# The attention's stores of y issued by ScalarE instead of SyncE, in a fused attention and two-network kernel

### What is the reference?

```python
def _attn_ref(r, k, v, w, u):
    B, H, S, D = r.shape                       # 4, 8, 768, 48
    state = np.zeros((B, H, D, D), dtype=np.float32)
    y = np.zeros_like(r)
    for t in range(S):
        kt, vt, rt = (k[:, :, t], v[:, :, t], r[:, :, t])
        cur = np.einsum('bhd,bhe->bhde', u[None] * kt, vt)
        y[:, :, t] = np.einsum('bhd,bhde->bhe', rt, state + cur)
        state = w[None, :, :, None] * state + np.einsum('bhd,bhe->bhde', kt, vt)
    return y

def reference(**inputs):
    ...
    x = attn_out.transpose(0, 2, 1, 3).reshape(B, S, H * D)
    x = _moe_ref(x=x, **moe_kwargs)      # relu, normalised half, mix over tokens, gate, project
    return _moe2_ref(x=x, **moe2_kwargs) # relu, conv of 3 taps, sigmoid gate, project
```

### What does the change do?

The function that stores y of an item moves, unchanged but for the engine that waits and issues, from SyncE's program to ScalarE's. In ScalarE's period n it stands behind the scaling of level 4 of item n-1, so ahead of the scaling of level 2 of item n; the copy of y that it stores stands one instruction further ahead. SyncE's period n now begins with the load of r and k, which waits for y of item n-2 to be finished by TensorE.

```diff
@@ SyncE
-        def store(n):
-            h, b = n % HP, n // HP
-            sp.wait_ge(y_ready, n + 1)
-            for par in range(2):
-                rows = slice((2 * h + par) * D, (2 * h + par + 1) * D)
-                sp.dma_start(y_d[rows, b * S:(b + 1) * S], y[own(par), n % 2, :]).then_inc(y_stored[n % 2], 16)
...
         for n in range(ITEMS + 2):
-            if n >= 2:
-                store(n - 2)
             if 2 <= n and n + 2 < ITEMS:
                 load_rk(n + 2)
@@ ScalarE
+        def store(n):
+            h, b = n % HP, n // HP
+            act.wait_ge(y_ready, n + 1)
+            for par in range(2):
+                rows = slice((2 * h + par) * D, (2 * h + par + 1) * D)
+                act.dma_start(y_d[rows, b * S:(b + 1) * S], y[own(par), n % 2, :]).then_inc(y_stored[n % 2], 16)
...
                 copy_y(n - 2)
             if before:
                 scale_r(n - 1, 4)
+            if n >= 2:
+                store(n - 2)
             if this:
                 scale_r(n, 2)
                 high_part(2 * n + 1)
```

### Where does the old version spend its time?

One profiled execution on the slowest core, in us unless ns is written; L12 is line 12 of the kernel. 1 busy time (PEld: TensorE's weight loads), 2 busy tenths in 40 slices (PEclk: granted clock), 3 DMA queues, 4 the chain that ended last, 5 costly groups with the idle time before them and its releaser, 6 DMA issues.

```text
span 736.1 us, 22095 instructions
## 1 busy us (share of the span) xinstructions
PE 644.3 (88%) x9348; PEld 621.6 (84%) x9348; DVE 420.1 (57%) x870; ACT 332.6 (45%) x659; POOL 219.7 (30%) x205
## 2 busy tenths in 40 slices
PE   3678786876678798999998999999999999899997
PEld 3677676876678787999987999997899998799997
DVE  3665565556655365138867226887324977612885
ACT  3344444444443253137574117665214756312765
POOL 3433233322332013113324212442221432312233
PEclk9565866557656699999999999999999999999999
DMA  9544455636551130000030000003000001000001
GB/s 221 159 124 112 135 144 160 175 110 165 134 140 47 36 103 1 1 1 1 1 109 21 0 0 0 0 0 128 0 0 0 0 0 64 0 0 0 0 0 65
DMA packets 19209, 43.38 MB, mean 59 GB/s; under 512 B 2816, under 2 KB 10112, under 8 KB 19136
## 3 DMA queue, kind: packets, MB, share of 16 engines
q1 hardware_dynamic: 19136, 42.30, 20.6%
HBM read 32.85 MB, written 9.44 MB: 57 GB/s over the span
## 4 chain that ended last, share of the span: by engine, by line
issue 45%; POOL 18%; POOLq 0%; PE 0%; ACT 0%
POOL gated L1004 14%; POOL vn L999 4%; PE acc L643 0%; POOLq L1003 0%; POOLq L998 0%; ACT work L747 0%; POOLq L996 0%; POOLq L995 0%; POOLq L994 0%; POOLq L1016 0%
## 5 line engine op out<-in xcount | busy, mean ns | idle before, releaser
L1004 POOL TENSOR_TENSOR gated<-work,gated 128x383 fp32r<-128x383 f32 (+1 forms) x96 | 110.1, 1161 | 257.5 <-ACT gated L747 257.5
L637 PE MATMUL prod<-xT,wr 128*128 128x384 f32 x864 | 158.1, 336 | 11.3 <-ACT hidden L744 11.3
L637 PEld LDWEIGHTS prod<-xT,wr 128*128 128x128 f32 x864 | 150.3, 188 | 14.2 <-ACT hidden L744 13.8
L416 PE MATMUL fine_ps<-rk 48*64 48x32 f32 x3840 | 104.7, 257 | 39.9 <-issue 32.5
L416 PEld LDWEIGHTS fine_ps<-rk 48*64 48x64 f32 x3840 | 96.6, 179 | 44.0 <-issue 37.2
L643 PE MATMUL acc<-wr,gated 128*128 128x384 f32 x576 | 105.6, 336 | 3.5 <-POOL gated L1004 3.5
L643 PEld LDWEIGHTS acc<-wr,gated 128*128 128x128 f32 x576 | 100.0, 188 | 5.7 <-POOL gated L1004 5.7
L637 PE MATMUL prod<-wr,vn 128*128 128x384 f32 x576 | 103.0, 335 | 1.8 <-ACT hidden L744 1.8
L637 PEld LDWEIGHTS prod<-wr,vn 128*128 128x128 f32 x576 | 99.9, 188 | 3.1 <-ACT hidden L744 3.1
L747 ACT ACTIVATE gated<-work 128x383 fp32r<-128x383 f32 (+1 forms) x96 | 50.0, 521 | 112.7 <-DVE work L948 112.1
L345 ACT ACTIVATE rk<-rk,wsq 112x384 f32<-112x384 f32 x96 | 58.5, 623 | 81.5 <-PE fine_ps L416 80.5
(11 more groups left out here) (75 smaller groups left out, 741.5 us busy)
## 6 DMA issues: line engine op xcount, KB each, us to landing
rk<-in_rk SPq DMA_DIRECT2D x28, 288.0 KB, 5.1
raw<-in_wpack SPq DMA_DIRECT2D x32, 240.0 KB, 6.2
kt<-in_kt SPq DMA_DIRECT2D x16, 288.0 KB, 6.3
vt<-in_v SPq DMA_DIRECT2D x16, 288.0 KB, 6.6
attention_out<-y SPq DMA_DIRECT2D x32, 144.0 KB, 2.3
x_in<-attention_out SPq DMA_DIRECT2D x4, 1152.0 KB, 5.9
out_dram<-work SPq DMA_DIRECT2D x16, 192.0 KB, 1.9
rk<-in_rk SPq DMA_DIRECT2D x4, 384.0 KB, 7.0
```

The source lines that it names most:

```text
L416: last = pe.matmul(out[:, j * HALF:(j + 1) * HALF].rearrange("p (n g) -> p n g", g=g), rk[own(par), s, 1, cols], right, start=True, stop=True)
L637: last = pe.matmul(out, left(a, k), right(c, k), start=(k == 0 and n == 0), stop=(k == kk - 1 and n == 2))
L1004: pool.tensor_tensor(gated[:, g % 2, 1, lo:hi], work[:, g % 2, lo:hi], gated[:, g % 2, 0, lo:hi].bitcast(fp32), ALU.subtract).then_inc(g_l ...
```

### How fast was the old version?

| | us |
|---|---|
| median of 3 runs | 737.51 (736.89 to 742.14) |
| the profiled execution | 737.84 |
| span of its trace | 736.1 |
| PE (TensorE) busy | 644.3 (88%) |
| DVE (VectorE) busy | 420.1 (57%) |
| ACT (ScalarE) busy | 332.6 (45%) |
| POOL (GpSimd) busy | 219.7 (30%) |

### Faster or slower?

The edit cost 0.8% of the run time.

| | before | after |
|---|---|---|
| median, us | 738.2 (20 runs) | 744.2 (20 runs) |
| lowest to highest | 732.79 to 742.85 | 741.19 to 748.66 |
| span of the trace | 736.1 | 742.6 |
| PE gaps that end on "issue", summed over lines, first 300 us | 48.0 | 53.2 |
| first matmul of the networks, us from the start | 262.0 | 268.6 |

The ratio is 1.008, 95% interval 1.0056 to 1.0103: slower by 6 us, where 1 us off was forecast. The networks start 6.6 us later and the span is 6.5 us longer, so the loss lies wholly in the attention. Busy times hardly moved, so TensorE's own work, at whatever clock it was granted, is about 1 us of it: PE 644.3 to 645.4 us, ACT 332.6 to 333.4, DVE 420.1 to 418.5.

What follows compares the result with a forecast made beforehand. TensorE was taken to set the attention's pace, with ScalarE and SyncE following. ScalarE's added issues counted 0 us, earlier loads 16 x 0 to 0.2 us off, about 1 us: forecast 736.5 us, range 731 to 742.

Steps and rivals of the forecast that it cites:

- The earlier loads end in idle time of ScalarE: Attention: r and k loads issued some 1.7 us earlier mostly spare ScalarE waiting; TensorE gains 0 to 0.2 us an item.
- The slack of some 3.4 us: After ScalarE's level 2 ends later, near 152.3, about 3.4 us of 4.3 remain before TensorE needs it for level 3.
- TensorE waited for nothing that the profile names: Attention's small products on TensorE: its longest list of own gaps, 32.5 us, has no named cause; changes there only widen the range.
- The stores' two issues cost ScalarE 0.81 us of slack, TensorE nothing: ScalarE's queue between levels 4 and 2: two added issues take 0.81 us an item, absorbed by slack and idle time.
- the strongest way to a slower end: Longer ScalarE issues, or a delayed weight piece and level 2 holding TensorE: 16 x 0.81 = 13 us, 750.5 us.

### Why was the prediction wrong?

**The main cause.** TensorE waits for its own instructions. They come 16 KB at a time through the DMA engines that also carry the loads, and a block's packet started a median of 1.0 to 1.1 us after TensorE had entered the block before it with the engines free of data, and 2.9 us (before) and 3.8 us (after) with them full. The change lets SyncE's loads start 1.7 us earlier, at the end of y instead of behind its copy and stores, so that they are in flight when the block is asked for that the next item's level 0 needs. TensorE's gaps in that level rose from 13.8 to 25.6 us (20.3 in a second profile of the same kernel), and those that the profile puts down to nothing from 48.0 to 53.2 us in all; the time rose by 6 us. With the loads of the changed kernel held back by about 2.4 us, until ScalarE's level 4, and nothing else undone, the level 0 gaps were 7.9 us and the ratio 1.0007 (0.998 to 1.0034) instead of 1.008, though not measured beside the change itself. That the earlier loads are needed for the loss is shown by this; that late instruction blocks are the way from them to the time is read from the traces.

**"The earlier loads end in idle time of ScalarE": half right.** ScalarE's waits for the load of r and k went from 30.1 to 1.4 us and bought nothing. But the step stopped there. It took an earlier load for at worst useless and gave it 0 to 0.2 us an item off (0 to 3.2 us for 16 items, of which it took 1), and that term had the wrong sign: starting the same loads earlier with SyncE still issuing the stores, behind them, cost 0.38% (0.14 to 0.62), 2.8 us. (The slack of some 3.4 us that it gives TensorE's level 3 comes to 3.5 by its own rows, which changes nothing.)

**"TensorE waited for nothing that the profile names": the step that failed.** The prediction named 32.5 us of such gaps and left them as a constant, at 0 us in its sum, with only a wider range for them. They and the 13.8 us in level 0, which it did not look at, were the part of TensorE's path that depends on the DMA traffic, and the change moves DMA traffic: the 13.8 became 25.6, the 32.5 became 25.2. 744.2 us lies above the range's 742.

**"The stores' two issues cost ScalarE 0.81 us of slack, TensorE nothing": right in effect, too large in size.** The issue runs beside the scaling that stands ahead of it in the queue. In the changed kernel:

```profile
137.86 0.61 ACT L336 ACTIVATE rk<-rk,wsq 112x384 f32<-112x384 f32 x1 [1.11 <-PE fine_ps L416]
137.86 0.80 ACTq L355 DMA_DIRECT2D attention_out<-y  x2
138.71 0.61 ACT L336 ACTIVATE rk<-rk,wsq 112x384 f32<-112x384 f32 x1 [0.24 <-PE fine_ps L416]
```

Level 4 and the issues start together at 137.86, and level 2 follows 0.24 us after level 4 instead of 0.81. An extra copy of 700 columns on ScalarE at the same place, in the kernel before, gave 0.9992 (0.9962 to 1.0023). So the strongest way to a slower end that was named, 750.5 us by a held TensorE, was not what happened either.

**What stays open.** Three runs of SyncE with the earlier loads and its own stores (the stores behind the loads, measured twice, and behind the weight pieces as well, once) gave 1.0019 to 1.0038; the change gave 1.0080 and 1.0086. By these values about half of the loss comes only when the earlier loads and ScalarE's stores meet; the intervals of the three end at 1.0050 to 1.0062, those of the change begin at 1.0056 and 1.0058, so the size of this half is uncertain. ScalarE's stores with late loads cost at most 0.34% (1.0007, 0.998 to 1.0034). In the profiles the gaps of blocks that were asked for with the engines over 90% busy with data were 43.4 and 38.0 us in the change, and 27.9 to 35.5 in those three runs (34.9 with the loads held until level 4), so the second queue of stores may lengthen the wait of the instruction queue; that is argued, not shown, as no run isolates it. The Trainium skill, "DMA: Bandwidth & Descriptors", "Queues, rings and completion order", says that each DMA engine takes turns between the queues that have work, a packet at a time (there a run of descriptors, typically 9 to 17). A second data queue beside the loads would then take turns from the instruction queue; but how a packet that needs about 1 us, and has turns, starts only 3.8 us after TensorE entered the block before, no run here tells. Cutting each weight piece to 8 KB took 0.58% off the kernel before and 0.9% off the change, and left the change 3 to 4 us slower, so the pieces are not most of the traffic in question.

Nor do all the gaps follow the ratios kernel by kernel. In all eleven profiles the networks take 474.0 to 474.1 us, so every difference between executions arises in the attention, and more "issue" gaps go with a longer span, but loosely: before 48.0 us (span 736.1), the change 53.2 and 54.6 (742.6 and 745.2), the loads first with SyncE's stores 54.5 and 56.4 (739.9 and 745.3), the change with its loads held until level 4 51.0 (739.9). One profile of each kernel is too few to say how much of the 6 us each group of gaps makes up.

### What carries over to other kernels?

In a stage of many small matmuls, idle time of TensorE that ends on nothing in the program can be a wait for instruction blocks: see whether the gaps fall at the same places of its program and end just behind packets of the instruction queue. If so, the moment at which loads start matters also where nobody waits for them, and a load that is issued earlier than it is needed can cost time. Before moving a DMA issue to another engine, ask which waits of the old queue it lifts, and so what else will now start sooner.

### What did the runs show of the hardware that was not expected?

- A packet with instructions never started before TensorE had entered the block before it (0.3 us after at the least, in 50 blocks of each of the two kernels), as if one block is asked for at a time. The waits for them took 48 us of the attention's 262 before, 3 us for each of 16 items, in a kernel whose loads keep the DMA engines about half busy.
- After the packet's landing it took TensorE another 1.2 to 1.8 us (median 1.4) to go on.
- Two DMA issues on ScalarE took 0.80 us of its queue, as on SyncE (0.81), but ran beside the scaling ahead of them; in the first profile of the change, issues took up to 1.66 us each, and ScalarE's idle time on "issue" was 4.1 us in all.
